# Last token tiles of the attention products at the full 128 rows and columns

### What does this kernel compute?

```python
batch, n_heads, seq, head_dim, r = 4, 4, 1088, 32, 8
def phi(x):                                   # 8 x 8 = 64 features per head
    a = einsum('rd,bhsd->bhsr', S1, x); b = einsum('rd,bhsd->bhsr', S2, x)
    return einsum('bhsi,bhsj->bhsij', a, b).reshape(*x.shape[:-1], r * r)
q_p, k_p = phi(q), phi(k)
kv = einsum('bhsf,bhsd->bhfd', k_p, v);  z = sum(k_p, axis=2)
x = einsum('bhsf,bhfd->bhsd', q_p, kv) / (einsum('bhsf,bhf->bhs', q_p, z)[..., None] + 1e-6)
x = x.transpose(0, 2, 1, 3).reshape(4, 1088, 128)
# then: relu(xk @ w_k)^2 @ w_v gated by sigmoid(xr @ w_r), xk and xr mixes of x and the token before
# then: h = relu(x @ w_in); (u * (w_spatial @ norm(v) + b)) @ w_out, w_spatial 1088 x 1088
```

### Which lines change?

Every attention product, transpose, copy and feature operation now takes the last tile at 128 rows and columns. The key buffer gets 64 columns of zeros behind the 1,088, set once; the values come from memory padded to nine whole tiles, the padding being zeros, in one transfer; the query buffer keeps in its last 64 columns what an earlier group left there. Copies out and feature operations of the short group are one each in place of two.

```diff
-    kraw = put("kraw", [P, S], F32)
+    kraw = put("kraw", [P, NT * P], F32)
...
-            sp.dma_start(kraw[:, :], kT[b]).then_inc(sm["k_in"], 16)
+            sp.dma_start(kraw[:, 0:S], kT[b]).then_inc(sm["k_in"], 16)
...
-            sp.dma_start(vraw[:, 0:FULL, :], vx[b, 0:FULL * P, :].rearrange("(t p) c -> p t c", p=P)) \
-              .then_inc(sm["v_in"], 16)
-            sp.dma_start(vraw[0:HALFT, FULL, :], vx[b, FULL * P:S, :]).then_inc(sm["v_in"], 16)
+            sp.dma_start(vraw[:, :, :], vx[b].rearrange("(t p) c -> p t c", p=P)).then_inc(sm["v_in"], 16)
...
-                tiles = 3 if g < NG - 1 else 2
-                whole = copy(ab[:, :, 0:tiles, :].rearrange("p a t c -> p t a c"),
-                             pb[:, 0:64 * tiles].rearrange("p (t a c) -> p t a c", a=2, c=H * R))
-                if g < NG - 1:
-                    whole.then_inc(sm["a_drained"], 1)
-                else:
-                    copy(ab[0:HALFT, :, 2, :], pb[0:HALFT, 128:192].rearrange("p (a c) -> p a c", a=2)) \
-                        .then_inc(sm["a_drained"], 1)
+                copy(ab[:, :, :, :].rearrange("p a t c -> p t a c"),
+                     pb[:, 0:192].rearrange("p (t a c) -> p t a c", a=2, c=H * R)).then_inc(sm["a_drained"], 1)
...
+        v_.memset(kraw[:, S:NT * P], 0.0).then_inc(sm["cleared"], 1)
...
-                for rows, t0, n in ([(P, 0, 3)] if g < NG - 1 else [(P, 0, 2), (HALFT, 2, 1)]):
-                    a = ab[0:rows, 0, t0:t0 + n, :].rearrange("p t (h i) -> p (t h) i", i=R)
...
+                a = ab[:, 0, :, :].rearrange("p t (h i) -> p (t h) i", i=R)
+                b = ab[:, 1, :, :].rearrange("p t (h j) -> p (t h) j", j=R)
+                dst = to[:, :, :].rearrange("p t (h i j) -> p (t h) i j", i=R, j=R)
+                full = [P, 3 * H, R, R]
+                v_.tensor_tensor(dst, a.unsqueeze(3).to_broadcast(full), b.unsqueeze(2).to_broadcast(full), ALU.mult) \
+                  .then_inc(done, 1)
...
-                    last = mm(pb[0:n, 64 * (t % 3):64 * (t % 3) + 64], kraw[:, P * t:P * t + n], sk[:, :],
+                    last = mm(pb[:, 64 * (t % 3):64 * (t % 3) + 64], kraw[:, P * t:P * t + P], sk[:, :],
...
-                        last = mm(KV[:, KV_COL[p]:KV_COL[p] + VW], features[0:n, t % 3, P * p:P * p + P],
-                                  vraw[0:n, t, VW * p:VW * p + VW], start=(t == 0 and p == 0), stop=(t == NT - 1 and p == 1))
+                        last = mm(KV[:, KV_COL[p]:KV_COL[p] + VW], features[:, t % 3, P * p:P * p + P],
+                                  vraw[:, t, VW * p:VW * p + VW], start=(t == 0 and p == 0), stop=(t == NT - 1 and p == 1))
...
-                    last = mm(pb[0:m, 64 * t:64 * t + 64], qraw[:, P * t:P * t + m], sk[:, :], start=True, stop=True)
+                    last = mm(pb[:, 64 * t:64 * t + 64], qraw[:, P * t:P * t + P], sk[:, :], start=True, stop=True)
...
-                        last = nc.tensor.transpose(pb[:, P * t:P * t + m], qp[0:m, t, P * p:P * p + P], ident[0:m, 0:m])
+                        last = nc.tensor.transpose(pb[:, P * t:P * t + P], qp[:, t, P * p:P * p + P], ident[:, :])
...
-                        last = mm(Q[0:m, at:at + VW], qfT[p][:, P * t:P * t + m], kv[:, p, :], start=True, stop=True)
+                        last = mm(Q[:, at:at + VW], qfT[p][:, P * t:P * t + P], kv[:, p, :], start=True, stop=True)
...
-                    last = nc.tensor.transpose(pb[:, P * t:P * t + m], x_tok[0:m, t, :], ident[0:m, 0:m])
+                    last = nc.tensor.transpose(pb[:, P * t:P * t + P], x_tok[:, t, :], ident[:, :])
...
-        "vx": c(np.concatenate([v_tokens, np.ones((B, S, PAIRS, 2), np.float32)], axis=3)).reshape(B, S, PAIRS * VW),
+        "vx": c(np.pad(np.concatenate([v_tokens, np.ones((B, S, PAIRS, 2), np.float32)], axis=3),
+                       ((0, 0), (0, NT * P - S), (0, 0), (0, 0)))).reshape(B, NT * P, PAIRS * VW),
```

More of the change, by code:

```diff
@@ L482, in _ @@
             g_.memset(vn_bias[at:at + 1, :].bitcast(F32), 1.0).then_inc(sm["ones_set"], 1)
-        pool.wait_ge(sm["v_in"], 32)
+        pool.wait_ge(sm["v_in"], 16)
         for s in range(FULL):
@@ L563, in k_maps, with maps @@
                 wait(act, sm["kp_set"], kb * NG + g - 1)
-                maps(kab[(kb * NG + g) % 2 if kind != "full" else g % 2], pb, g)
-            def maps(ab, pb, g):
-                tiles = 3 if g < NG - 1 else 2
-                whole = copy(ab[:, :, 0:tiles, :].rearrange("p a t c -> p t a c"),
-                             pb[:, 0:64 * tiles].rearrange("p (t a c) -> p t a c", a=2, c=H * R))
-                if g < NG - 1:
-                    whole.then_inc(sm["a_drained"], 1)
-                else:
-                    copy(ab[0:HALFT, :, 2, :], pb[0:HALFT, 128:192].rearrange("p (a c) -> p a c", a=2)) \
-                        .then_inc(sm["a_drained"], 1)
+                maps(kab[(kb * NG + g) % 2 if kind != "full" else g % 2], pb)
+            def maps(ab, pb):
+                copy(ab[:, :, :, :].rearrange("p a t c -> p t a c"),
+                     pb[:, 0:192].rearrange("p (t a c) -> p t a c", a=2, c=H * R)).then_inc(sm["a_drained"], 1)
             def q_maps(G, g):
@@ L580, in q_maps @@
                 wait(act, sm["qp_set"], G)
-                maps(qab, pb, (g + 1) % NG)
+                maps(qab, pb)
             def q_turned(G, n, g, p):
@@ L758, in _ @@
         v_.memset(sk[:, :], 0.0).then_inc(sm["cleared"], 1)
+        v_.memset(kraw[:, S:NT * P], 0.0).then_inc(sm["cleared"], 1)
         v_.memset(own_head[:, :], 0.0).then_inc(sm["cleared"], 1)
-        dve.wait_ge(sm["cleared"], 2)
+        dve.wait_ge(sm["cleared"], 3)
         for hh in range(2):
@@ L808, in k_features, with features @@
                     low_wait(dve, i - 1, FULL)
-                features(kab[(kb * NG + g) % 2 if kind != "full" else g % 2], to, g, sm["kp_set"])
-            def features(ab, to, g, done):
-                for rows, t0, n in ([(P, 0, 3)] if g < NG - 1 else [(P, 0, 2), (HALFT, 2, 1)]):
-                    a = ab[0:rows, 0, t0:t0 + n, :].rearrange("p t (h i) -> p (t h) i", i=R)
[L815 to L820, removed]
+                features(kab[(kb * NG + g) % 2 if kind != "full" else g % 2], to, sm["kp_set"])
+            def features(ab, to, done):
+                a = ab[:, 0, :, :].rearrange("p t (h i) -> p (t h) i", i=R)
[4 more added lines that the diff above has]
+                  .then_inc(done, 1)
             def kv_mask():
@@ L831, in q_features @@
                 drained(("q", g))
-                features(qab, qp, (g + 1) % NG, sm["qp_set"])
+                features(qab, qp, sm["qp_set"])
             def divide(G):
@@ L1087, in k_project @@
                 for t in range(3 * g, 3 * g + 3):
-                    n = min(P, S - P * t)
-                    last = mm(pb[0:n, 64 * (t % 3):64 * (t % 3) + 64], kraw[:, P * t:P * t + n], sk[:, :],
+                    last = mm(pb[:, 64 * (t % 3):64 * (t % 3) + 64], kraw[:, P * t:P * t + P], sk[:, :],
                               start=True, stop=True)
@@ L1095, in k_values @@
                 if g == 0:
-                    pe.wait_ge(sm["v_in"], 32 * (kb + 1))
+                    pe.wait_ge(sm["v_in"], 16 * (kb + 1))
                     wait(pe, sm["xtok_set"], (kb - 1) * NG + 2 if kind != "lead" else 0)
@@ L1112, in q_project @@
                 for t in range(3):
-                    m = min(P, n - P * t)
-                    last = mm(pb[0:m, 64 * t:64 * t + 64], qraw[:, P * t:P * t + m], sk[:, :], start=True, stop=True)
+                    last = mm(pb[:, 64 * t:64 * t + 64], qraw[:, P * t:P * t + P], sk[:, :], start=True, stop=True)
                 last.then_inc(sm["a_full"], 1)
```

### Where does the old version spend its time?

The page is one execution under the profiler, slowest core; times in us unless marked ns, Lnnn a source line. Parts: engine busy times, 40 slices in busy tenths (PEclk is TensorE's granted clock), DMA queues, the critical chain, the costliest instruction groups (busy, mean ns, idle before and its releaser), DMA issues.

```text
span 497.5 us, 8022 instructions
## 1 busy us (share of the span) xinstructions
PE 472.4 (95%) x2784; PEld 439.4 (88%) x2784; DVE 267.5 (54%) x567; ACT 243.1 (49%) x529; POOL 52.4 (11%) x97
## 2 busy tenths in 40 slices
PE   8999979999999998999999998999999999999996
PEld 8856657889999997988999998897899998899996
DVE  4366788784254336976253434778434434843221
ACT  2396579783234336876233333888333333532221
POOL 4300002320000000430000000233000000420000
PEclk9999999999999999999999999999999999999999
DMA  7970001002001001002000000000000000000000
GB/s 230 401 178 18 8 10 58 2 3 61 2 0 33 2 17 44 28 0 62 0 0 32 0 1 15 27 1 0 2 0 17 2 16 14 0 1 1 17 17 13
DMA packets 12284, 16.57 MB, mean 33 GB/s; under 512 B 1184, under 2 KB 10272, under 8 KB 12256
## 3 DMA queue, kind: packets, MB, share of 16 engines
q1 hardware_dynamic: 10656, 10.89, 7.1%
q0 software_dynamic: 1456, 5.30, 3.2%
q10 hardware_dynamic: 144, 0.00, 0.0%
HBM read 13.96 MB, written 2.23 MB: 33 GB/s over the span
## 4 chain that ended last, share of the span: by engine, by line
PE 81%; DVE 9%; ACT 4%; issue 3%; DMA 1%; SPq 0%; DVEq 0%; POOL 0%; ACTq 0%; POOLq 0%
PE bank L1064 22%; PE bank L1066 20%; PE bank L1065 20%; PE bank L1139 3%; PE bank L1103 3%; PE bank L1176 2%; PE bank L1157 2%; PE bank L1236 2%; PE bank L1235 2%; DMA vraw<-vx 1%; PE bank L1126 1%; DVE ws_lo L791 1%; PE bank L1114 1%; PE bank L1089 1%; PE bank L1071 1%
## 5 line engine op out<-in xcount | busy, mean ns | idle before, releaser
L1064 PE MATMUL bank<-ws_hi,vn_hi 128*128 128x384 f32 (+1 forms) x384 | 127.7, 332 | 6.2 <-DVE vn_lo L941 4.8
L1066 PE MATMUL bank<-ws_hi,vn_lo 128*128 128x384 f32 (+1 forms) x384 | 126.1, 328 | 0.0
L1065 PE MATMUL bank<-ws_lo,vn_hi 128*128 128x384 f32 (+1 forms) x384 | 126.1, 328 | 0.0
L1064 PEld LDWEIGHTS bank<-ws_hi,vn_hi 128*128 128x128 f32 x384 | 72.1, 188 | 10.1 <-DVE vn_lo L941 7.4
L1065 PEld LDWEIGHTS bank<-ws_lo,vn_hi 128*128 128x128 f32 x384 | 72.2, 188 | 0.6
L1066 PEld LDWEIGHTS bank<-ws_hi,vn_lo 128*128 128x128 f32 x384 | 72.1, 188 | 0.0
L606 ACT ACTIVATE k<-bank 128x384 f32<-128x384 f32 (+1 forms) x96 | 45.2, 471 | 48.6 <-PE bank L1066 33.5
L642 ACT ACTIVATE u<-bank 128x384 f32<-128x384 f32 (+1 forms) x48 | 22.8, 474 | 75.3 <-PE bank L1066 75.0
L499 POOL TENSOR_TENSOR rstd<-mv,scalars 128x1 f32<-128x1 f32 x36 | 16.5, 459 | 380.5 <-DVE mv L927 380.5
L515 ACT ACTIVATE gt_hi<-gt 128x384 fp32r<-128x384 f32 (+1 forms) x48 | 24.3, 506 | 59.2 <-PE bank L1066 42.9
L957 DVE TENSOR_TENSOR gt_lo<-gt,gt_hi 128x384 fp32r<-128x384 f32 (+1 forms) x48 | 25.6, 534 | 48.3 <-ACT gt_hi L515 48.3
(11 more groups left out here) (129 smaller groups left out, 910.7 us busy)
## 6 DMA issues: line engine op xcount, KB each, us to landing
ws<-wsT POOLq DMA_DIRECT2D x8, 544.0 KB, 9.0
kraw<-kT SPq DMA_DIRECT2D x4, 544.0 KB, 4.2
vraw<-vx SPq DMA_DIRECT2D x4, 528.0 KB, 4.7
qraw<-qT SPq DMA_DIRECT2D x8, 192.0 KB, 2.9
outT<-ob SPq DMA_DIRECT2D x8, 192.0 KB, 1.9
qraw<-qT SPq DMA_DIRECT2D x4, 160.0 KB, 2.2
outT<-ob SPq DMA_DIRECT2D x4, 160.0 KB, 1.8
raw_half<-wsT POOLq DMA_DIRECT2D x2, 272.0 KB, 15.6
```

The lines of the kernel that those rows point to most:

```text
L1064: mm(dst, w[0], x[0], start=start, stop=False)
L1065: mm(dst, w[0], x[1], start=False, stop=False)
L1066: return mm(dst, w[1], x[0], start=False, stop=stop)
```

### How fast was the old version?

| what | value |
|---|---|
| time, median of 3 runs (lowest to highest) | 499.82 us (499.24 to 501.81) |
| the profiled execution: its time, its span | 499.27 us, 497.5 us |
| TensorE matmul (PE) busy | 472.4 us, 95% of the span |
| TensorE weight load (PEld) busy | 439.4 us, 88% |
| VectorE (DVE) busy | 267.5 us, 54% |
| ScalarE (ACT) busy | 243.1 us, 49% |
| share of TensorE in the chain that ended last | 81% |
| granted TensorE clock, mean | 0.999 |

### Did it help?

New time over old: 0.9894, so faster.

The changed kernel took 495.48 us (median of 4 runs, 494.41 to 496.12) beside 500.81 us for the kernel before in the same comparison (499.24 to 502.12). The ratio is 0.9894, 95% interval 0.9863 to 0.9926: 1.1% faster, some 5 us. The forecast was 499.0 us, between 497.5 and 500.7.

What follows compares the result with a forecast made beforehand. TensorE, busy for 95% of the span, was taken to bound the kernel. Transposes -0.4 us, feature waits -0.3 us and values -0.1 us summed to -0.8 us, giving 499.0 us, between 497.5 and 500.7 us.

Steps and rivals of the forecast that it cites:

- The projections, key sums and attention product stream the same columns as before: TensorE's own time: 64 or 66 columns per tile as before, only rows or weight columns grow; nothing expected.
- The short group's query transposes took 0.99 us in the chain that ended last and a whole group's 0.88: TensorE's transposes: half tiles seem to save nothing, whole ones may save about 0.1 us per batch, -0.4 us in all.
- the sum: All terms of the forecast together: -0.4 us transposes, -0.3 us feature waits, -0.1 us values, making -0.8 us.
- A shorter way through ScalarE and VectorE saves 0.3 us of waits: Short query group: one feature operation and one copy replace two each, shortening TensorE's waits before the transposes; -0.3 us.
- The values may arrive 0.1 us sooner: TensorE's 0.5 us wait at the start: one transfer without the second issue may land sooner; -0.1 us.
- The slower side: 12 longer transposes cost 0.9 us, more rows delay first values 0.4 us, giving 501.1 us; slower by over 0.5%: 0.04.

### Why was the prediction wrong?

The main cause of the 4 to 5 us gained is TensorE's own time. In the kernel before, each time TensorE went from whole 128 x 128 tiles to a half tile and back, a passage, it lost on balance about 0.16 us (half tile with 64 weight columns) or 0.26 us (64 rows). There were eight such passages per batch, which cost 1.67 us, 6.7 us in four batches; the change removes them all. With TensorE's instructions changed alone, the copies, feature operations and transfers left split, the kernel took 495.5 us (ratio 0.9921, 0.9904 to 0.9937); with all the rest of the change and TensorE's old instructions it took 499.99 us (1.0003, 0.9983 to 1.0024).

That it is the passage and not the half tile was shown by order alone. With the two half tiles of the query transposes put next to each other, the transposes fell from 1.08 to 0.77 us; with the two half tiles of the key sums put apart, those rose from 1.52 to 1.82 us. The whole kernel took 0.9982 (0.9971 to 0.9993) of the time before in the first case, and 1.0016 (0.9999 to 1.0033) in the second, where the time alone doesn't settle it. The Trainium skill, "TensorEngine Tiling (Array Packing)", section "Tiling Modes", says that changing the tiling mode drains the engine. The trace is in keeping with that: in the transposes the weight loader, held by nothing that the profile shows, stood 0.17 us before each change to 64 rows and 0.07 us before each change back. The page gives no price, and doesn't say whether a plain product with 64 rows or columns is such a change of mode; that TensorE drains here is not shown by itself.

Point by point:

- *The projections, key sums and attention product stream the same columns as before, so nothing was expected from them.* This step failed. The columns that stream are the same, and still the short group saved 0.15 us in each projection, 0.27 in the key sums and 0.33 in the attention product: 0.90 us per batch, more than half of the whole. Streamed columns were not all that a tile cost here; the shape of its neighbours counted.
- *The short group's query transposes took 0.99 us in the chain that ended last and a whole group's 0.88, so whole ones may save 0.1 us per batch.* The sign was right, as was the reading that half tiles save nothing, and the size wrong. A row of that chain starts where the work before ends and stops where the last record ends, by ends that are modelled, and it hides most of the pause. From start to start of the next work the same two groups took 1.09 us (38.87 to 39.96) and 0.71 us (23.34 to 24.05), and in the stage behind the loop's last pass 1.08, against 0.57 for a whole group in that pass: 0.51 us. The transposes back, 0.26 us, were left out of the sum altogether.
- *A shorter way through ScalarE and VectorE saves 0.3 us of waits.* It saved none: TensorE waited 1.2 us for query features, four times, before and after. All four waits stood at the second, whole, group of a batch, which the change leaves alone.
- *The values may arrive 0.1 us sooner.* The 0.5 us wait for the first values is gone, but it was gone as well with two transfers and TensorE's instructions alone, and even in the kernel before with nothing but the order of the last key sums changed. It differs from one profiled execution to the next, and the single transfer isn't shown to save anything.
- *The slower side*, longer transposes (0.9 us) and 6% more rows of values (0.4 us), didn't come: whole transposes start 0.11 us apart, and so do two half ones that stand next to each other, so the longer ones cost nothing that the trace shows.

What the sum lacked on the other side is the time given back. TensorE's listed waits grew from 21.8 to 23.8 us. Most of it is one place, three times in the run: the token mix, shortly after the query transposes of the short group, waits for VectorE's `vn_lo`, the low part of the normalised values. Kernel before, the first of them, and an operation of VectorE that runs shortly before `vn_lo`:

```profile
108.39 0.44 PE L1064 MATMUL bank<-ws_hi,vn_hi 128*128 128x384 f32 x1 [0.38 <-DVE vn_lo L941]
...
106.65 0.56 DVE L862 TENSOR_TENSOR xr_lo<-xr,xr_hi 128x384 fp32r<-128x384 f32 x1 [1.45 <-ACT xr_hi L515]
```

The changed kernel:

```profile
106.22 0.44 PE L1055 MATMUL bank<-ws_hi,vn_hi 128*128 128x384 f32 x1 [0.90 <-DVE vn_lo L932]
...
104.48 0.56 DVE L853 TENSOR_TENSOR xr_lo<-xr,xr_hi 128x384 fp32r<-128x384 f32 x1 [1.34 <-ACT xr_hi L513]
```

The wait grew by 0.52 us where the transposes had saved 0.51: TensorE came sooner, `vn_lo` hardly (the wait ended 8.45 us after the one before it, and after the change 8.27 us). VectorE itself had stood 1.45 us, and 1.34 after the change, for ScalarE's `xr_hi`, one of a row of ScalarE's operations with no idle time between them. So 6.7 us saved less 2.0 us of longer waits is 4.7 us, beside a span that fell by 4.9 us. On average TensorE is the limit (95% busy), but in that stretch ScalarE and VectorE behind it set the time, though each is busy for only half of the span.

### What carries over to other kernels?

A rest tile of 64 rows or columns between whole tiles isn't half price: on an engine that is otherwise full of whole tiles, filling it up to 128 with zeros or with rows nobody reads was cheaper here, though TensorE got no fewer instructions. Where it can't be filled up, put the half tiles of a group next to each other, so that the engine changes shape once. And where other engines are next in line, expect to get back less than TensorE saves: here 6.7 us became 4 to 5. To price such a thing from a trace, compare start to start the same product of a whole and of a short group; durations of matmul records, 272 ns for the half transposes and 279 ns for whole ones before the change, hide it.

### What did the runs show of the hardware that was not expected?

A passage cost 0.15 to 0.17 us on balance with 64 weight columns and 0.26 to 0.31 us with 64 rows, whether one or two half tiles lay in it. The change of shape itself seems to cost the same in both: a tile of 64 weight columns has two records, each of which takes 0.06 us in place of 0.11 when it stands among its like, so about 0.1 us has to be added to the 0.16, which is an estimate from these distances. One passage less saved 0.26 us in the attention product too, where no half tile was taken away.

Not every odd size pays. The token mix has a product of 97 rows (line 1236 of the kernel before) between whole ones; it starts 0.18 us after its neighbour, and the next one 0.18 us after it, as whole ones of 384 columns do, and the weight loader doesn't stand before it. Sizes other than 64, 97 and 128 were not tried.

In the profiled execution of the kernel with merged copies, feature operations and value transfer, but TensorE's old instructions, the granted TensorE clock was 0.53 from 354.0 to 357.4 us, about the lower of its two levels (1.2 and 2.4 GHz), right after TensorE had waited 0.87 us for VectorE. Its windows (us, busy time and count of PE, PEld, DVE, ACT and POOL, clock, DMA share, GB/s):

```profile
354.00:357.40 3.40, 3.40 (x11) 3.40 (x12) 2.89 (x6) 0.59 (x2) 0.00 (x0) 0.53 0.01 2
```

The kernel before, after a wait of 0.86 us, kept the full clock, so the wait alone doesn't bring the dip on:

```profile
354.00:357.40 3.40, 3.40 (x20) 3.40 (x21) 2.77 (x6) 0.47 (x2) 0.00 (x0) 1.00 0.00 0
```

11 matmuls against 20 in the same time: such a dip, which the one execution has and the other hasn't, moves a single span by 1.6 us (9 matmuls of 0.18 us), a third of the effect sought here. Of the 25 runs of the kernel before, the five with a mean granted clock of 0.994 or 0.995 took 500.98 to 501.87 us, where the median was 499.66. That is why the verdicts above rest on repeated runs and on start-to-start distances, not on the spans of single profiles.
